# Loading queries and keys in turned layout, with the first stretch of attention reordered

### What is the reference?

```python
# q, k, v: (2, 8, 768, 64), block 32, window 16, nb = 24
k_sum = k.reshape(B, H, nb, block, D).max(axis=3)
v_sum = v.reshape(B, H, nb, block, D).mean(axis=3)
scores_l = scale * np.matmul(q, k.transpose(0, 1, 3, 2))
mask_l = np.abs(pos[:, None] - pos[None, :]) < window
scores_s = scale * np.einsum('bhsd,bhnd->bhsn', q, k_sum) + np.log(block)
scores_all = np.concatenate([np.where(mask_l, scores_l, -1e9), scores_s], axis=-1)
a = softmax(scores_all)
attn = np.matmul(a, np.concatenate([v, v_sum], axis=2))     # then experts: x, w1, w2
                                                            # then relu(x @ w_in)**2 @ w_out
```

### Which lines change?

q and k are now loaded straight into `q_side` and `k_side`, one transfer for each head, with rows j*128+p at partition p; runs in DRAM are then one row of 64 floats. The regroupings go, and the moves out of PSUM are contiguous. `load_qk(1)` stands ahead of the near loads. The embedding is loaded from ScalarE's queue. The fill of pair 1 is in banks 7 and 6 with its third part between the first turned probabilities and the next scores. In `scores`, the near columns no longer wait for the block maxima, whose columns come last. Rows 64 to 95 of `v_win` aren't zeroed; the near load brings 17 rows instead of 15. The means of pairs 0 and 1 go from `v_mean` to `v_win` without DRAM, and the loads of `v_blk` 1 and the store of the first means stand behind `load_qk(2)`.

```diff
-        q_heads = q.rearrange("b h (p j) d -> p (b h) (j d)", p=P)
-        k_heads = k.rearrange("b h (p j) d -> p (b h) (j d)", p=P)
+        q_heads = q.rearrange("b h (j p) d -> p (b h) j d", p=P)
+        k_heads = k.rearrange("b h (j p) d -> p (b h) j d", p=P)
...
             def load_qk(pair):
-                for dst, src, loaded, copied in ((k_raw, k_heads, k_loaded, k_regrouped),
-                                                 (q_raw, q_heads, q_loaded, q_regrouped)):
-                    if not (isinstance(pair, int) and pair == 0):
-                        sp.wait_ge(copied, pair)
-                    sp.dma_start(dst[:, :, :, :].rearrange("p h j d -> p h (j d)"),
-                                 src[:, bass.ds(2 * pair, 2), :]).then_inc(loaded, 16)
+                par = pair % 2
+                for dst, src, loaded, turned in ((k_side, k_heads, k_loaded, 2), (q_side, q_heads, q_loaded, 3)):
+                    if pair >= 2:
+                        sp.wait_ge(qk_filled, 3 * (pair - 2) + turned)
+                    for hh in range(2):
+                        sp.dma_start(dst[par][:, :, hh, :], src[:, 2 * pair + hh, :, :]).then_inc(loaded[par], 16)
 
...
-                    sp.dma_start(dst[PAD + QS:NEAR, 0:SUBS - 1, hh, 0:D], src[0:PAD, 0, 1:SUBS, :])\
+                    sp.dma_start(dst[PAD + QS:SUM0, 0:SUBS - 1, hh, 0:D], src[0:SUM0 - PAD - QS, 0, 1:SUBS, :])\
...
                 for hh in range(2):
-                    mean = mean_heads[:, bass.ds(4 * it + 2 * par + hh, 1), :]
-                    sp.dma_start(v_win[slot][SUM0:COLS, :, hh, 0:D], mean.broadcast_to([NSUM, SUBS, D]))\
+                    row = NSUM * (2 * par + hh)
+                    sp.dma_start(v_win[slot][SUM0:COLS, :, hh, 0:D],
+                                 v_mean[row:row + NSUM, 0:1, :].broadcast_to([NSUM, SUBS, D]))\
                       .then_inc(v_loaded[slot], 16)
 
-            sp.dma_start(emb_sb[:, :], emb).then_inc(emb_loaded, 16)
             load_qk(0)
             sp.dma_start(v_blk[:, 0, :], v_blocks[:, 0, :]).then_inc(vb_loaded[0], 16)
-            sp.dma_start(tau_sb[:, 0:1], tau.broadcast_to([P, 1])).then_inc(tau_loaded, 16)
+            load_qk(1)
             sp.wait_ge(zeros_made, 1)
             load_near(0, 0, free=True)
-            load_qk(1)
+            sp.dma_start(tau_sb[:, 0:1], tau.broadcast_to([P, 1])).then_inc(tau_loaded, 16)
             sp.wait_ge(zeros_made, 2)
             load_near(0, 1, free=True)
             sp.wait_ge(mean_made, 1)
-            sp.dma_start(mean_dram[0:P, :], v_mean[:, 0, :]).then_inc(means_stored[0], 16)
-            sp.dma_start(v_blk[:, 1, :], v_blocks[:, 1, :]).then_inc(vb_loaded[1], 16)
-            sp.wait_ge(means_stored[0], 16)
             load_means(0, 0)
             load_means(0, 1)
             load_qk(2)
+            sp.dma_start(v_blk[:, 1, :], v_blocks[:, 1, :]).then_inc(vb_loaded[1], 16)
+            sp.dma_start(mean_dram[0:P, :], v_mean[:, 0, :]).then_inc(means_stored[0], 16)
             sp.dma_start(v_blk[:, 2, :], v_blocks[:, 2, :]).then_inc(vb_loaded[2], 16)
             load_qk(3)
+            sp.wait_ge(means_stored[0], 16)
...
-                after(pool.memset(v_win[i][QS:SUM0, :, :, :], 0.0))
...
-                if f == 0:
-                    pe.wait_ge(k_regrouped, pair + 1)
+                if pair == 1 and f == 1:
+                    pe.wait_ge(q_loaded[par], 32)
+                    pe.wait_ge(emb_moved, 1)
+                elif pair == 1 and f == 2:
+                    pe.wait_ge(qk_moved_act, 2 * pair + 1)
+                elif f == 0:
+                    pe.wait_ge(k_loaded[par], 32 * (pair // 2 + 1))
                     if not first:
                         pe.wait_ge(qk_moved_act, 2 * pair)
                 elif f == 1:
-                    pe.wait_ge(q_regrouped, pair + 1)
+                    pe.wait_ge(q_loaded[par], 32 * (pair // 2 + 1))
                     if not first:
                         pe.wait_ge(qk_moved_act, 2 * pair + 1)
...
-                pe.wait_ge(kmax_made, pair + 1)
+                pe.wait_ge(qk_moved_dve, pair + 1)
...
+                pe.wait_ge(kmax_made, pair + 1)
+                for t in range(GT):
                     for s in range(2):
                         i = 2 * (GT * g + t) + s
                         for hh in range(2):
...
-                    pe.wait_ge(emb_moved, 1)
+                    pe.wait_ge(qk_moved_dve, 2)
...
-            for f in range(3):
-                fill(0, 1, f)
-            pair_step(0, 0, True)
+            fill(0, 1, 0)
+            fill(0, 1, 1, bank=6)
+            pair_step(0, 0, True, between=lambda: fill(0, 1, 2))
...
-                act.copy(k_t[par][:, PAD:PAD + S].rearrange("p (c j) -> p j c", j=TILES)[:, 0:4, :],
-                         psum[:, bank, :].rearrange("p (j c) -> p j c", c=P)).then_inc(qk_moved_act, 1)
+                act.copy(k_t[par][:, PAD:PAD + 4 * P], psum[:, bank, :]).then_inc(qk_moved_act, 1)
 
             def move_q(it, par, bank=7):
 
                 pair = 2 * it + par
                 act.wait_ge(qk_filled, 3 * pair + 3)
-                act.activation(q_t[par][:, :].rearrange("p (c j) -> p j c", j=TILES)[:, 2:6, :],
-                               psum[:, bank, :].rearrange("p (j c) -> p j c", c=P), ACT.Copy, scale=SCALE)\
+                act.activation(q_t[par][:, 2 * P:6 * P], psum[:, bank, :], ACT.Copy, scale=SCALE)\
                    .then_inc(qk_moved_act, 1)
-
-            def regroup_q(it, par, first=False):
-
-                pair = 2 * it + par
-                act.wait_ge(q_loaded, 16 * (pair + 1))
-                if not first:
-                    act.wait_ge(qk_filled, 3 * pair - 3)
-                act.copy(q_side[par][:, :, :, :].rearrange("p j h d -> p h j d"), q_raw[:, :, :, :])\
-                   .then_inc(q_regrouped, 1)
 
...
+            act.dma_start(emb_sb[:, :], emb).then_inc(emb_loaded, 16)
...
-            regroup_q(0, 0, first=True)
             move_k(0, 0, first=True)
             move_q(0, 0, bank=5)
             exps(0, 0, 0, first=True)
-            regroup_q(0, 1, first=True)
             move_k(0, 1, first=True)
-            move_q(0, 1)
-            pair_step(0, 0, True, first=True)
+            pair_step(0, 0, True, first=True, between=lambda: move_q(0, 1))
             pair_step(0, 1, True)
...
-                src = psum[:, bank, :].rearrange("p (j c) -> p j c", c=P)
-                dve.tensor_copy(k_t[par][:, PAD:PAD + S].rearrange("p (c j) -> p j c", j=TILES)[:, 4:6, :],
-                                src[:, 0:2, :])
-                dve.tensor_scalar(q_t[par][:, :].rearrange("p (c j) -> p j c", j=TILES)[:, 0:2, :],
-                                  src[:, 2:4, :], SCALE, None, ALU.mult).then_inc(qk_moved_dve, 1)
+                dve.tensor_copy(k_t[par][:, PAD + 4 * P:PAD + 6 * P], psum[:, bank, 0:2 * P])
+                dve.tensor_scalar(q_t[par][:, 0:2 * P], psum[:, bank, 2 * P:4 * P], SCALE, None, ALU.mult)\
+                   .then_inc(qk_moved_dve, 1)
 
...
-                if 0 < pair < PAIRS - 3:
-                    regroup_k(*((it + 1, 1) if par == 0 else (it + 2, 0)))
...
+
+            def add_halves():
                 dve.wait_ge(half_summed, 1)
...
-                dve.memset(v_win[i][QS:SUM0, 1:SUBS - 1, :, 0:D], 0.0)
...
-            regroup_k(0, 0, first=True)
             embeddings()
...
             row_max(0, 0, 1)
-            regroup_k(0, 1, first=True)
-            move_kq(0, 1, first=True)
+            add_halves()
+            move_kq(0, 1, first=True, bank=6)
             key_max(0, 1)
```

More of the change, by code:

```diff
@@ L165, in build @@
         hots.close()
-        q_raw = sb("q_raw", [P, 2, TILES, D], scope=one)
-        k_raw = sb("k_raw", [P, 2, TILES, D], scope=one)
+        sb("filler2", [P, 4 * TILES * D], scope=one)
         q_side = [sb(f"q_side{i}", [P, TILES, 2, D], scope=one) for i in range(2)]
@@ L249, in build @@
         before_made = sem("before_made")
[L250 to L253, removed]
+        k_loaded = [sem(f"k_loaded{i}") for i in range(2)]
+        q_loaded = [sem(f"q_loaded{i}") for i in range(2)]
         v_loaded = [sem(f"v_loaded{i}") for i in range(4)]
@@ L796, in wait_turned, with pair_step @@
                 pe.wait_ge(xt_moved[1], pairs)
-            def pair_step(it, par, fills):
+            def pair_step(it, par, fills, between=None):
                 pair = 2 * it + par
@@ L802, in pair_step @@
                 turn_probs(it, par, 0)
+                if between:
+                    between()
                 scores(*nxt, 0)
@@ L1156, in move_pair, with pair_step @@
                    .then_inc(xt_moved[half], 1)
-            def pair_step(it, par, fills, first=False):
+            def pair_step(it, par, fills, first=False, between=None):
                 pair = 2 * it + par
@@ L1161, in pair_step @@
                 move_prob(it, par, 0)
+                if between:
+                    between()
```

(4 more changed lines are left out.)

### What did one profiled run look like?

How to read it: one execution, slowest core, us unless ns; L and a number is a source line. 1 busy time by engine, 2 the same in 40 slices (tenths; PEclk the granted TensorE clock), 3 DMA queues, 4 the chain that set the end, 5 groups by cost and what they waited for, 6 DMA issues and landing times.

```text
span 541.1 us, 9598 instructions
## 1 busy us (share of the span) xinstructions
PE 515.8 (95%) x3866; PEld 442.7 (82%) x3866; DVE 270.2 (50%) x442; ACT 234.6 (43%) x413; POOL 89.9 (17%) x123
## 2 busy tenths in 40 slices
PE   7598978799999999999999999999999999999997
PEld 6487867688998989899888888888888888888885
DVE  6577877667766867547762323243222334222222
ACT  5586856655675664535652222133222233222221
POOL 6671221212553021351010000000000000000000
PEclk9798999899999999999999999999999999999999
DMA  8955677895869848687410000040000012000002
GB/s 244 272 165 129 189 191 233 237 358 170 296 207 348 294 168 306 191 315 250 161 57 0 1 0 1 15 141 0 2 1 0 1 39 79 0 1 0 1 0 78
DMA packets 62657, 69.53 MB, mean 129 GB/s; under 512 B 22512, under 2 KB 47088, under 8 KB 62232
## 3 DMA queue, kind: packets, MB, share of 16 engines
q1 hardware_dynamic: 59160, 57.36, 33.5%
q0 software_dynamic: 3456, 11.60, 6.2%
HBM read 58.88 MB, written 10.06 MB: 127 GB/s over the span
## 4 chain that ended last, share of the span: by engine, by line
PE 84%; DVE 5%; DMA 5%; SPq 2%; ACT 1%; issue 1%; POOL 1%; ACTq 0%; DVEq 0%; POOLq 0%
PE psum L932 26%; PE psum L934 25%; PE psum L933 25%; DMA k_raw<-in_k 1%; PE psum L926 1%; DMA x_rows_sb<-x_rows,gather_tab 1%; PE psum L718 1%; DMA v_blk<-in_v 1%; PE psum L1036 1%; POOL v_blk L581 1%; DVE neg_max L1397 1%; DMA mean_rows<-v_mean 1%; PE psum L845 1%; PE psum L780 1%; SPq L378 1%
## 5 line engine op out<-in xcount | busy, mean ns | idle before, releaser
L1781 DVE TENSOR_TENSOR h_sq<-h_relu 128x512 f32<-128x512 f32 x48 | 33.2, 692 | 140.2 <-ACT h_relu L1331 140.2
L1331 ACT ACTIVATE h_relu<-psum 128x512 f32<-128x512 f32 x48 | 28.7, 598 | 145.8 <-PE psum L934 145.8
L932 PE MATMUL psum<-wb_hi,h_hi 128*128 128x512 f32 x208 | 82.5, 396 | 0.1
L934 PE MATMUL psum<-wb_hi,h_lo 128*128 128x512 f32 x208 | 81.1, 390 | 0.0
L933 PE MATMUL psum<-wb_lo,h_hi 128*128 128x512 f32 x208 | 81.0, 389 | 0.0
L932 PE MATMUL psum<-x_hi,win_hi 128*128 128x512 f32 x192 | 74.9, 390 | 0.0
L933 PE MATMUL psum<-x_lo,win_hi 128*128 128x512 f32 x192 | 74.7, 389 | 0.0
L934 PE MATMUL psum<-x_hi,win_lo 128*128 128x512 f32 x192 | 74.7, 389 | 0.0
L932 PE MATMUL psum<-x_hi,wa_hi 128*128 128x256 f32 x224 | 63.8, 285 | 0.0
L934 PE MATMUL psum<-x_hi,wa_lo 128*128 128x256 f32 x224 | 63.4, 283 | 0.0
L933 PE MATMUL psum<-x_lo,wa_hi 128*128 128x256 f32 x224 | 63.4, 283 | 0.0
(11 more groups left out here) (211 smaller groups left out, 873.4 us busy)
## 6 DMA issues: line engine op xcount, KB each, us to landing
w_raw<-in_moe_w SPq DMA_DIRECT2D x56, 512.0 KB, 5.6
win_raw<-in_moe_w_in POOLq DMA_DIRECT2D x8, 512.0 KB, 6.5
w_raw<-in_moe_w_out SPq DMA_DIRECT2D x8, 512.0 KB, 4.4
k_raw<-in_k SPq DMA_DIRECT2D x8, 384.0 KB, 3.6
q_raw<-in_q SPq DMA_DIRECT2D x8, 384.0 KB, 4.9
v_blk<-in_v SPq DMA_DIRECT2D x3, 1024.0 KB, 6.1
v_win<-in_v SPq DMA_DIRECT2D x16, 192.0 KB, 3.5
x_rows<-x_all SPq DMA_DIRECT2D x8, 384.0 KB, 4.8
```

Source lines behind the costliest of these rows:

```text
L932: pe.matmul(o, l_hi, r_hi, start=start, stop=False)
L934: return pe.matmul(o, l_lo, r_hi, start=False, stop=stop)
L1331: act.activation(h_relu[f % 2][:, :], ps_h2[:, f % 2, :], ACT.Relu).then_inc(relu_made, 1)
L1781: dve.tensor_tensor(h_sq[f % 2][:, :], h_relu[f % 2][:, :], h_relu[f % 2][:, :], ALU.mult)\
```

### How fast was the old version?

| what | value |
|---|---|
| time, median of 3 runs | 543.22 us (543.08 to 545.64) |
| the profiled execution | span 541.1 us |
| TensorE busy in the span | 515.8 us, 95% |
| VectorE, ScalarE, GpSimd busy | 270.2, 234.6, 89.9 us |
| chain of work that ended last | PE 84%, DVE 5%, DMA 5%, SPq 2% |

### Faster or slower?

The kernel now needs 3.8% more time.

| | before | after |
|---|---|---|
| median | 543.36 us | 565.2 us (563.68 to 565.93) |
| ratio, 95% interval | 1 | 1.0375 (1.034 to 1.0411) |
| profiled execution, span | 541.1 us | 564.1 us |

What follows compares the result with a forecast made beforehand. The prediction took TensorE's idle stretches in the first 60 us, with loads through full DMA queues, as the bound. At 46 us: +3.0 - 2.4, about +0.6; later pairs return some 2; net -1.4, 541.8 us, range 538.0 to 546.5.

Steps and rivals of the forecast that it cites:

- The change removes two memsets of 1.12 us.: First stretch, DVE: two memsets of 1.12 us go, beside the regrouping of k (0.56) and of q (0.83).
- The first stretch gains about 5 us.: Start of the kernel: pair 1 fills right behind pair 0's scores; first turned probabilities at about 15 instead of 21.68 us.
- The second load of v_blk comes 3 to 6 us later, and for that k of pair 4 comes 2 to 4 us later.: Chain of waits to 46.24 us: v_blk, put behind the means and pair 2, lands 3 to 6 us later, delaying pair 4.
- The 4.9 us from the landing of k of pair 4 to its second fill shrink to about 2.5.: Between k of pair 4 landing (41.34) and the fill at 46.24 us: ACT and DVE are free, so 4.9 becomes 2.5.
- The sum at this point: At 46 us, pair 4's fill: +3.0 from later loads, -2.4 from the shorter stretch, about +0.6 us.
- The strongest way to the other side: Full DMA queues: small packets cost 3 us per pair, pair 4 lands 6 later, end 546.5 us; slower overall given 0.22.
- Halved moves, lighter engines return some 2 us in the later pairs.: Later pairs: lighter ACT and DVE steps return some 2 us where TensorE waits; k's strided 1.08 us move is halved.

### Why was the prediction wrong?

The main cause of the 3.75% is one number in one load. The last near load of each head brings 17 rows instead of 15, so that rows 64 to 95 of `v_win` needn't be zeroed. With 15 rows and the zeros put back, and all else of the change kept, the kernel took 547.1 us (ratio to before 1.0055) instead of 565.2 (1.0375). With the 17 rows put into the kernel before and its zeros taken out, nothing else, it took 2.73% longer, about 15 us. Behind each of the 16 such loads SyncE's next issue took 2.0 to 3.2 us, where the same issues took 0.4 to 0.8; the queues moved 18 GB/s in such a stretch, against 203 to 270 with packets of the same size. As SyncE issues nearly all loads of this stage from one list, its stalls add up (some 31 us of issue time) and TensorE waits for k: the fill of pair 2 began 6.0 us later than with 15 rows, that of pair 7 12.4 us later. A run with 16 rows in the kernel before was as fast as one with 15 (ratio 0.9983). The reading is that a transfer is shared out over the DMA engines by its number of rows, and that 17, a prime above 16, leaves all of it to one engine; the traces show the rate of about one engine, not which one it is. No run kept the zeros with 17 rows, so that their absence has no share in it rests on where the stalls stand.

The Trainium skill has this rule, on the page DMA: Bandwidth & Descriptors, in the section "Why a DMA increments its semaphore by 16 and not by 1": a transfer runs on the largest number of engines up to 16 that divides the size of the slowest dimension (of those larger than 1) on both sides, and one of its examples of a count that leaves one engine is 127 partitions. By that rule 15, 16 and 17 rows run on 15, 16 and 1, and what the traces show fits it: 0.38 to 0.41 us for the issue of 12 KB behind 15 and 16 rows, 2.5 us and 18 GB/s behind 17.

Step by step:

- **"The change removes two memsets of 1.12 us."** This is the step that failed. The zeros were booked as a gain and their price, two more rows in 16 transfers, wasn't booked at all: the forecast has no term for this load. Removed and paid for, they cost 15 to 17 us.
- **The first stretch gains about 5 us.** The gain was there: the first turned probabilities came at 14.32 us instead of 21.68, against about 15 expected. But it bought nothing, even without the 17 rows. With 15 rows TensorE then waited 8.02 us for k of pair 2, and the fill of pair 2 began at 25.73, against 25.37 in the kernel before. The forecast had no term for pair 2.
- **The second load of v_blk comes 3 to 6 us later, and for that k of pair 4 comes 2 to 4 us later.** Both came later than that. With 17 rows, v_blk was asked for at 30.14 instead of 15.55; with 15 rows still at 24.21, 8.7 us later, and k of pair 4 landed at 48.4 instead of 41.3, 7 us later. But the place of v_blk isn't what set it: with q and k in turned layout alone, and the order as before, k of pair 4 landed at 48.0, and with 15 rows and v_blk put ahead of the means at 48.5. The place of v_blk is worth 3.1 us all the same (the ratio fell from 1.0055 to 0.9998), by a way that stays open; in that run TensorE waited 0.70 us at pair 4 instead of 4.51. The forecast for all of the change was a ratio of 0.9974; without the 17 rows it was 1.0055, and this place is 0.0057 of that distance of 0.0081.
- **The 4.9 us from the landing of k of pair 4 to its second fill shrink to about 2.5.** With the turned layout alone they were 2.4, at a granted clock of 1.00. In the kernel after, and with 15 rows, they were 4.1: no other engine was waited for, but TensorE had just been idle for 6.46 and 4.51 us, and the granted clock was 0.50, half of full speed. The sum at this point, put at 0.6 us behind the kernel before, was 6.3 us with 15 rows (52.50 against 46.24) and 14.7 in the kernel after (60.94).
- **The strongest way to the other side: small packets hold the loads back, pair 4 lands 6 us later, and the kernel takes 546.5.** The loads did as it says and the time didn't. With the turned layout alone k of pair 4 landed 6.7 us later, and the kernel took 0.9971 of its time. Nor is it where the 20 us are: the DMA share in the worst stretch of the kernel after, 20 to 30 us, was 0.40.
- **Halved moves, lighter engines return some 2 us in the later pairs.** The moves of k and q out of PSUM fell from 1104 to 586 ns and from 1111 to 597 ns on ScalarE, as estimated. From the fill of pair 4 to that of pair 7 the turned layout alone took 3.7 us less than the kernel before, all of the change with 15 rows 1.0 less. Of the 3.7 only 1.6 are left at the end: in its first 125 us TensorE's longest waits were for k (10.1 us).
- **Means from SBUF.** The forecast gave this no term of its own, and none shows: with the means through DRAM, in the order of before, and 15 rows the ratio was 0.9981, with the means from SBUF and v_blk ahead of them 0.9998, which the intervals don't tell apart.

With 15 rows, the second v_blk asked for from ScalarE's queue, pair 2 asked for before the means and the second zeros moved back on VectorE, the rest of the change is a gain: 542.5 us, 0.9951 (0.9928 to 0.9973) of before.

### What carries over to other kernels?

Before a transfer's number of rows is changed, ask how it divides by the DMA engines: going from 15 to 17 rows of the same packets cost this kernel 15 us, and 16 rows cost nothing that could be measured. When a load's issue takes far longer than its like, look at the transfer just ahead of it on that queue, and at the rate in the DMA view: 18 GB/s with a busy issuer was a queue held up here, not a full one. Where one engine issues all loads from one list, sum the list first; the place of one early load in it (v_blk, 3.1 us here) can outweigh what the compute engines save (1.6 us with the turned layout alone). And follow a gain to the next thing waited for: 7 us won ahead of pair 2 were gone at its fill.

### What did the runs show of the hardware?

- A 17-row load is itself issued in 0.27 us, faster than one of 15 rows (0.42 us); only the next issue on that queue pays, 2.0 to 3.2 us. The row of the load that causes the stall looks cheaper than before.
- A transfer of a single row of 11 packets, 2.8 KB, took 0.81 us to issue, more than 64 rows of 12 packets, 192 KB, with 0.59 to 0.64.
- The copy of the means from SBUF to SBUF took about 0.8 us to issue (median of four, 796 ns), the same shape from DRAM 0.41.
- Eight pairs of q and k in 256-byte packets instead of 1,536-byte ones raised the count of packets from 62,657 to 83,393 in the run of the layout alone, and the time didn't suffer (ratio 0.9971). SyncE was held up by them, though: the two issues of q of pair 3 took 5.24 us there, the one of the kernel before 0.37.
- With the turned layout alone, the 36 matmuls behind the landing of k of pair 4 kept TensorE busy for 2.35 us at a granted clock of 1.00; it had been idle for 0.67 us before them. In the kernel after with 15 rows the same stretch was 35 matmuls in 4.09 us at a granted clock of 0.50, behind 4.51 us of idle time.
